# A linear-attention, mixture-of-experts and projection kernel: w3, q and k given turned, keys in reverse order, three rows of w3 folded together, scores by the whole array with zeros in the keys' tile

**Profiler page.** One profiled execution on the slowest core, in us unless ns is written; L12 is line 12 of the kernel. 1 busy time (PEld: TensorE's weight loads), 2 busy tenths in 40 slices (PEclk: granted clock), 3 DMA queues, 4 the chain that ended last, 5 costly groups with the idle time before them and its releaser, 6 DMA issues.

```text
span 866.9 us, 10303 instructions
## 1 busy us (share of the span) xinstructions
PE 849.0 (98%) x4048; PEld 693.7 (80%) x4048; DVE 270.9 (31%) x414; ACT 186.4 (22%) x317; POOL 159.2 (18%) x238
## 2 busy tenths in 40 slices
PE   7996999999999999999999999999999999999998
PEld 5885888888888888888888888888888888888886
DVE  4224564232323232323232323242423212211212
ACT  4233552111232111122111132121233111111111
POOL 7704474000242000143000143000043100000000
PEclk9997999999999999999999999999999999999999
DMA  8646855000123000123000123000020000100101
GB/s 268 183 48 152 214 124 158 0 13 1 38 72 110 0 12 0 36 73 109 0 12 0 28 81 97 13 1 0 13 85 1 0 1 1 48 0 0 49 0 49
DMA packets 76580, 45.28 MB, mean 52 GB/s; under 512 B 40072, under 2 KB 67208, under 8 KB 76552
## 3 DMA queue, kind: packets, MB, share of 16 engines
q1 hardware_dynamic: 76392, 44.86, 19.0%
q10 hardware_dynamic: 160, 0.02, 0.0%
HBM read 40.66 MB, written 4.22 MB: 52 GB/s over the span
## 4 chain that ended last, share of the span: by engine, by line
PE 90%; POOL 4%; DMA 3%; issue 1%; DVE 1%; ACT 0%; SPq 0%; POOLq 0%; DVEq 0%
PE bank L833 45%; PE bank L851 10%; PE bank L856 10%; PE bank L852 10%; DMA pow_scratch<-pw_pad 3%; PE bank L916 2%; PE bank L915 2%; PE bank L920 2%; PE bank L776 2%; PE bank L797 1%; PE bank L803 1%; POOL part L373 1%; POOL err L374 1%; PE bank L763 1%; PE bank L815 1%
## 5 line engine op out<-in xcount | busy, mean ns | idle before, releaser
L833 PE MATMUL bank<-xh,uph 128*128 128x512 f32 (+1 forms) x480 | 187.6, 391 | 0.0
L833 PE MATMUL bank<-xh,upl 128*128 128x512 f32 (+1 forms) x480 | 187.3, 390 | 0.0
L833 PE MATMUL bank<-xl,uph 128*128 128x512 f32 (+1 forms) x480 | 187.3, 390 | 0.0
L429 ACT ACTIVATE hidh<-hid 128x512 fp32r<-128x512 f32 x120 | 75.8, 632 | 492.1 <-DVE hid L648 425.5
L648 DVE SCALAR_TENSOR_TENSOR hid<-bank,pb 128x512 f32<-128x512 f32 x96 | 66.3, 691 | 293.7 <-PE bank L833 292.0
L851 PE MATMUL bank<-hidh,dnh 128*128 128x512 f32 x384 | 152.5, 397 | 0.0
L852 PE MATMUL bank<-hidh,dnl 128*128 128x512 f32 x384 | 150.0, 391 | 0.0
L389 POOL TENSOR_TENSOR upl<-raw,uph 128x512 fp32r<-128x512 f32 (+1 forms) x40 | 51.6, 1290 | 438.9 <-ACT uph L429 438.9
L547 DVE TENSOR_TENSOR hidl<-hid,hidh 128x512 fp32r<-128x512 f32 x120 | 83.9, 700 | 83.7 <-ACT hidh L429 83.7
L833 PEld LDWEIGHTS bank<-xh,uph 128*128 128x128 f32 x480 | 90.1, 188 | 20.3
L833 PEld LDWEIGHTS bank<-xl,uph 128*128 128x128 f32 x480 | 90.1, 188 | 19.8
(11 more groups left out here) (90 smaller groups left out, 719.5 us busy)
## 6 DMA issues: line engine op xcount, KB each, us to landing
raw<-in_moe_w SPq DMA_DIRECT2D x80, 256.0 KB, 3.1
w_raw<-in_moe_w SPq DMA_DIRECT2D x7, 512.0 KB, 3.9
q_in<-in_q SPq DMA_DIRECT2D x12, 256.0 KB, 3.9
k_in<-in_k SPq DMA_DIRECT2D x12, 256.0 KB, 4.0
v_in<-in_v SPq DMA_DIRECT2D x12, 256.0 KB, 3.0
pb<-route_scratch SPq DMA_DIRECT2D x12, 256.0 KB, 3.3
out<-fin SPq DMA_DIRECT2D x12, 256.0 KB, 2.1
wo_raw<-in_moe_w_out SPq DMA_DIRECT2D x3, 512.0 KB, 7.3
```

The costliest lines, as they stand in the source:

```text
L429: return nc.scalar.activation(dst, src, ACT.Copy)
L833: last = mm(bank[:, :], x, y, start=kt == 0 and i == 0, stop=kt == KT - 1 and i == 2)
```

**Old kernel.**

- median of 3 runs: 868.25 us (868.02 to 868.3)
- span of the profiled execution, first to last instruction: 866.9 us
- outside that span, against the median: 1.35 us
- PE busy: 849.0 us (98%), 4048 matmuls
- PEld busy: 693.7 us (80%)
- DVE, ACT, POOL busy: 270.9, 186.4, 159.2 us
- bytes moved by DMA: 45.28 MB, mean 52 GB/s

**Reference program.**

```python
def _attn_ref(q, k, v, lam):            # q, k, v: (2, 8, 768, 64); blocks of 64 positions
    Dmask = np.where(rel >= 0, lam[:, None, None] ** rel, 0.0)
    lam_pow = lam[:, None, None] ** (pos[None, :, None] + 1)
    for b in range(nb):
        intra = np.einsum('bhic,bhjc->bhij', qb, kb) * Dmask[None]
        intra = np.einsum('bhij,bhjd->bhid', intra, vb)
        inter = np.einsum('bhid,bhde->bhie', qb * lam_pow[None], kv_state)
        out[:, :, sl] = intra + inter
        kb_dec = kb * rev_pow[None]
        kv_state = lam_block * kv_state + np.einsum('bhsd,bhse->bhde', kb_dec, vb)

x = attn_out as (1536, 512)
x = sum_e p[:, e] * (relu(x @ moe_w1[e]) @ moe_w2[e])      # 4 experts, 512 -> 1024 -> 512
out = (((x @ w1) * (x @ w2)) @ w3) @ w_out                 # 512 -> 1024, 1024 -> 1024 -> 512
```

**Change tried.**

- **w3** is given turned by the host (`w3T`, per 128 rows, 2 KB to a partition), so PE makes no transposes for it; ACT and DVE split it straight from SBUF, in halves. All 8 rows of w3 have a place in SBUF, so its loads wait for nothing.
- **Three rows together**: rows 0 to 2 are folded at once, the loop over w_out's 8 tiles outside, the rows inside; rows 3 to 7 follow one by one. A row from the third on waits for an earlier row's low part (`fold_lo`).
- **q and k** are given turned; PE's `turn` and ACT's copies from it are gone. k is also given untransposed, for `k_dec`. Keys (and v with them) are in reverse order within a chunk, so that `decay` can be read from the 8 rows of powers themselves, which are now written once (8 x 256 numbers).
- **Scores**: the turned keys' tile has the other head's 64 rows at zero, and is the stationary tile; 8 matmuls of 128 columns replace 4 of 256. POOL zeroes the two tiles `kT` at the start. Even heads' scores are in one bank, odd heads' in another; `probs x v` takes the four even heads first, then the four odd ones.
- **Order**: the next chunk's scores stand ahead of `qs x state`; DVE masks the next chunk ahead of splitting this one's output. Outputs alternate between two banks. k, v, q and kT have 2 buffers each. `scale_q` reads q from SBUF where it read PSUM. Up-weights of the experts are given so that a partition's 2 KB are contiguous.

```diff
-            chain(nc.gpsimd.memset(ident[:, :], 0.0))
-            nc.gpsimd.affine_select(out=ident[:, :], in_=ident[:, :], compare_op=ALU.not_equal, fill=1.0,
-                                    base=0, pattern=[[-1, P]], channel_multiplier=1).then_inc(ident_ready, 1)
...
-            nc.gpsimd.memset(qz[:, :, :, :], 0.0)
-            nc.gpsimd.memset(state[:, :, :, :], 0.0).then_inc(zeros_ready, 1)
+            nc.gpsimd.memset(state[:, :, :, :], 0.0)
+            nc.gpsimd.memset(kT[:, :, :, :, :], 0.0).then_inc(zeros_ready, 1)
...
-            sp.dma_start(pow_d[:, :, 0:ROW], pw_pad[:, :].unsqueeze(1).to_broadcast([H, P, ROW])).then_inc(pow_out, 16)
+            sp.dma_start(pow_d[:, :], pw_pad[:, :]).then_inc(pow_out, 16)
             sp.wait_ge(pow_out, 16)
-            sp.dma_start(decay[:, :, :], bass.AP(pow_d.tensor, P - 1, [[ROW, P], [head, H], [1, P]])
+            sp.dma_start(decay[:, :, :], bass.AP(pow_d.tensor, 0, [[1, P], [ROW, H], [1, P]])
...
+            for i in range(2, NCH):
+                sp.wait_ge(scored, 2 * (i - 1))
+                load_chunk(i, "kT")
+                sp.wait_ge(q_scaled, scalings(i - 2))
+                load_chunk(i, "q")
+                if i % NT < NT - 1:
+                    sp.wait_ge(k_decayed, updates(i - 2))
+                    load_chunk(i, "k")
+                sp.wait_ge(attended, i - 1)
+                sp.wait_ge(kv_done, updates(i - 2))
+                load_chunk(i, "v")
...
-            turn_row(0, 0, 1, halves=True)
-            with pe.Fori(0, FT // 2 - 1) as g:
-                for j in range(2):
-                    fold(2 * g + j, j, lambda: turn_row(2 * g + j + 1, 1 - j, g + j + 1))
-            fold(FT - 2, 0, lambda: turn_row(FT - 1, 1, FT // 2))
+            for m in range(FT):
+                for row in range(TOGETHER):
+                    fold_step(row, m)
+            for row in range(TOGETHER, FT):
+                pe.wait_ge(fold_lo, row - TOGETHER + 1)
+                for m in range(FT):
+                    if row == FT - 1 and m == FT // 2:
+                        scores(0)
+                    fold_step(row, m)
...
+            def scores(i):
+                s = i % 2
+                pe.wait_ge(kT_ld[s], 32 * (i // 2 + 1))
+                pe.wait_ge(qT_ld[s], 16 * (i // 2 + 1))
+                for p in range(HP):
+                    for r in range(2):
+                        last = mm(ps[2 + r][:, p * P:(p + 1) * P], kT[:, s, p, r, :], qT_in[:, s, p, :],
+                                  start=True, stop=True)
+                        if p == HP - 1:
+                            last.then_inc(scored, 1)
...
-                    for h in range(H):
-                        if h % HP == 0:
-                            pe.wait_ge(probs_ready, 2 * (b * NT + n) + h // HP + 1)
-                        p, r = divmod(h, 2)
-                        rows = slice(r * D, (r + 1) * D)
-                        last = mm(ps[4][rows, p * P:(p + 1) * P], v_in[:, n % 3, h * D:(h + 1) * D],
-                                  probs[:, h, :], start=p == 0, stop=n == 0, skip_group_check=True)
+                for r in range(2):
+                    pe.wait_ge(probs_ready, 2 * i + r + 1)
+                    rows = slice(r * D, (r + 1) * D)
+                    for p in range(HP):
+                        h = 2 * p + r
+                        last = mm(bank[rows, p * P:(p + 1) * P], v_in[:, i % 2, h * D:(h + 1) * D],
+                                  probs[:, h, :], start=p == 0, stop=n == 0, skip_group_check=True)
...
+            for i in range(NCH):
+                n = i % NT
+                last = outputs(i)
+                if n == 0:
+                    last.then_inc(attended, 1)
+                if i < NCH - 1:
+                    scores(i + 1)
+                if n >= 1:
+                    from_state(i).then_inc(attended, 1)
+                if n < NT - 1:
+                    update(i)
...
-                nc.vector.tensor_tensor(qs[:, n % 2, :, :], ps[0][:, :].rearrange("p (a i) -> p a i", a=HP),
+                nc.vector.tensor_tensor(qs[:, i % 2, :, :], qT_in[:, i % 2, :, :],
                                         q_pow[:, :, :], ALU.mult).then_inc(q_scaled, 1)
```

More of the change, by code:

```diff
@@ L215, in _, with k_loads, decays @@
+        def k_loads(i):
+            return sum(j % NT < NT - 1 for j in range(i % 2, i + 1, 2))
+        def decays(i):
+            b, n = divmod(i, NT)
+            return b * (NT - 2) + min(n, NT - 2)
         @block.sync
         def _(sp):
[L217 to L223, removed]
@@ L456, in unit_high @@
+            for r in range(FT - ROWS, FT):
+                fold_high(r)
             def unit_high(kind, f, slot, loads):
@@ L819, in _, with fold_step @@
-            turn(0, 0)
-            fold(FT - 1, 1, lambda: scores(0, 0))
-            with pe.Fori(0, B - 1) as b:
-                attention(b, False)
-            attention(B - 1, True)
+            def fold_step(row, m):
+                if m % 4 == 0:
+                    pe.wait_ge(row_lo, row_count(row, m // 4))
+                pe.wait_ge(wo_lo, m + 1)
+                ms = slice(m * P, (m + 1) * P)
+                for i, (x, y) in enumerate(split3((w3h[:, row % ROWS, ms], w3l[:, row % ROWS, ms]),
+                                                  (dnh[:, m, :], dnl[:, m, :]))):
+                    last = mm(fold_bank(row)[:, :], x, y, start=m == 0 and i == 0, stop=m == FT - 1 and i == 2)
+                if m == FT - 1:
+                    last.then_inc(fold_done, 1)
@@ new lines, in from_state, with update @@
+            def from_state(i):
+                pe.wait_ge(q_scaled, scalings(i))
+                pe.wait_ge(state_ready, updates(i - 1))
+                for p in range(HP):
+                    last = mm(out_bank(i)[:, p * P:(p + 1) * P], state[:, p, :, :], qs[:, i % 2, p, :],
+                              start=False, stop=True, skip_group_check=True)
+                return last
+            def update(i):
+                pe.wait_ge(k_decayed, updates(i))
+                for h in range(H):
+                    p, r = divmod(h, 2)
+                    last = mm(kv_bank[r * D:(r + 1) * D, p * D:(p + 1) * D], k_dec[:, h, :],
+                              v_in[:, i % 2, h * D:(h + 1) * D], start=True, stop=True)
+                last.then_inc(kv_done, 1)
@@ L826, in up @@
+            pe.wait_ge(fold_lo, FT)
             def up(bank, slabs, f, cols, done):
```

517 lines of the change are left out of this document (249 added, 268 removed).

**Predicted.** PE bound the kernel, its long stretch delayed by the late tables' pause and lowered clock. Attention from 57.4 plus 58.3 starts that stretch at 115.7, 18.4 sooner: 866.9 - 18.4 = 848.5, plus 1.35 gives 849.8 us; range 844.5 to 856.

**Outcome.** Change in run time: -2.1%.

The changed kernel takes 849.12 us (median of 4 runs, 848.57 to 851.33), the kernel before 868.27 (868.02 to 868.73): a ratio of 0.9785, 95% interval 0.9771 to 0.9799. The prediction was 849.8. The profiled execution took 849.13, 1.83 more than its span of 847.3, at a mean granted clock of 1.00.

What follows compares the result with a forecast made beforehand.

Steps and rivals of the forecast that it cites:

- The fold: Fold of w3 ahead of attention: first matmul about 5.9, 192 matmuls 44.0, end at 55.6 us instead of 64.19.
- The tables: POOL's powers ready at 49.6, each subtraction costing POOL 0.38; write 2.2, then 5.6 to attention at 57.4 us.
- both of my bounds: Table's write to HBM: between 2.1 us (write of `out`) and 5.7 (scattered write of `route_scratch`); 2.2 taken.
- The clock: PE's clock rises near 12 us and stays up through a 1.8 us pause before attention, avoiding the old 2.8 loss.
- One chunk: Attention chunk on PE: 5.18 us instead of 5.48, with `probs x v` at 1.78, 0.76 more than before.
- Waits in attention: Attention over 12 chunks: 1.0 us for the ends and short waits, within 58.3 in all.
- POOL held for the whole of a subtraction: Rival, POOL's powers: 0.6 instead of 0.38 us per subtraction, tables 3.5 later, 856 in all; 8 in 100.
- `probs x v` going two at a time whatever the order: Rival, attention: order of heads would not matter, 9.1 us less, 841 in all; 7 in 100.
- The fold didn't hide the tables: Refers to the rival, start of attention: tables hidden by the fold, PE doesn't pause, 848.0 us; 15 in 100.
- The slow write: Rival, table's write to HBM: nearer 5.7 us and the clock falls, 856, or 853 at half that delay; 12 in 100.
- the slow table read: Rival, reading `decay` by 1024 pieces from 8 KB: a load of 25 us would give 874; 3 in 100.
- the last term: Whole run: the median of the runs lies 1.35 us above the profiled span.

Runs made afterwards that it cites:

- experiment 3: Changed kernel with 8 more DVE subtractions ahead of the routing sums, both inputs in SBUF, results unused: 854.09 us.
- experiment 4: Changed kernel with 8 more DVE subtractions, each reading one of its two inputs from a PSUM bank: 848.49 us.
- experiment 2: Changed kernel with the large table put back, every row of powers written 128 times and decay read from there: 872.73 us, 1.005 of the kernel before.
- experiment 6: Changed kernel with `probs x v` taking heads 0, 1, 2, ... in turn, after waiting for both masks: 851.22 us.
- experiment 7: Changed kernel with the next chunk's q and kT loads issued ahead of this chunk's k and v, q first: 851.53 us.
- experiment 8: Changed kernel with a semaphore of its own for the load of `decay`: 847.79 us, 0.9763 of the kernel before.
- experiment 9: Changed kernel with a separate semaphore for `decay` and loads per chunk in the order v, q, kT, k, weight piece: 847.14 us.
- experiment 10: Changed kernel with separate `decay` semaphore, loads ordered v, q, kT, k, weight piece, and `probs x v` heads in turn in 9 of 12 chunks: 846.06 us.
- experiment 1: Kernel before with only the small table: keys and values reversed within a chunk, powers written once: 857.96 us, ratio 0.9877.
- experiment 5: Changed kernel with row 0 of w3 folded alone at first instead of rows 0 to 2 together: 850.78 us.

**Why the prediction came out right.**

Where each step stands, against what was measured in the profiled execution:

| step | predicted | measured |
|---|---|---|
| first matmul of the fold | 5.9 | 5.85 |
| clock rises | near 12 | 11.8 |
| end of the fold | 55.6 | 54.72 |
| powers ready | 49.6 | 50.08 |
| write of the table | 2.2 | 1.30 |
| end of the write to first `probs x v` | 5.6 | 5.8 |
| attention begins | 57.4 | 57.20 |
| one chunk without waits | 5.18 | 4.86 |
| work of the 12 chunks | 57.3 | 54.4 |
| ends and waits in attention | 1.0 | 3.1 |
| attention | 58.3 | 57.6 |
| long stretch | 732.7 | 732.5 |
| run's time above the span | 1.35 | 1.83 |

- **The fold** ended 0.9 sooner: the wait of 0.6 that I allowed for row 1 was 0.06 (its matmul starts at 7.33), the one of 0.4 for row 3 was 0.3, and 192 matmuls at the upper level take 43.7 us and not 44.0. It changes nothing, as the tables come later.
- **The tables.** The loss of POOL was 0.38 per subtraction in the prediction, 0.40 in the trace (POOL's small operations took 6.4 us more in all than before the change, for 16 more subtractions), 0.37 in experiment 3. The rule of the Trainium skill, SBUF — State Buffer, "Who interferes with whom", is confirmed in kind by experiments 3 and 4: two inputs in SBUF hold POOL, one in PSUM does not. In size, POOL gets one operation in between every time, so it loses 0.37 and not the whole 0.61 of each. The write was 1.30, below both of my bounds: 8 pieces of 1 KB are quicker than any write that the trace of before shows. The errors nearly cancel: +0.5 for the powers, -0.9 for the write, +0.2 behind it.
- **The clock** has a mean of 1.0 in all four runs; in the profiled one it stayed up after a pause of 2.49 us. The prediction held a pause of 1.8; the real margin is thinner than that suggests, since at 3.56 us the clock fell in one kernel and not in another. That it rose near 12, as forecast, was in part luck: in experiments 2 to 4 and 6 to 10, whose PE program is the same up to the pause, the spacing of the matmuls fell to 0.23 us at 9.7 to 12.9, and the fold ended at 53.71 to 55.39. With a fold that ends at 53.7 the same tables leave a pause of 3.5.
- **One chunk** is 0.32 below the forecast. Nearly all of it is `probs x v`, 1.47 from start to start and not 1.78: the direction was right (records of one half are 0.109 us apart in the single records too, as forecast from the earlier trace rows) but where the halves meet, the first odd record starts while 3 even ones are still to come, which saves 0.37 instead of 0.1. The 0.1 for the change of tiles is there: from the last record of `probs x v` (67.61) to the first of the scores (67.81) are 0.20 us instead of 0.109. And 1.75 - 0.1 + 0.1 is 1.75, not the 1.78 of the prediction. The Trainium skill, TensorEngine Tiling (Array Packing), "Key Properties", has tiles at different positions running at once; the trace of experiment 6 agrees, with 16 records in 1.05 us.
- **Waits in attention** were the weakest term: I took 1.0 for ends and short waits and found 3.1 (q 2.06, k_dec 0.78, state 0.29). "On SP behind it stand kT, q and k of the next chunk, which have a chunk more" counted the queue's order and not its length: ahead of q come v, a weight piece and two loads of kT, 0.4 + 0.4 + 1.2 us of issuing, and q then needs about 4.3 us to land. The work of the chunks, 2.9 us less than forecast, hid this error.
- **Rivals.** POOL held for the whole of a subtraction fell, by the trace and by experiment 3. `probs x v` going two at a time whatever the order fell: experiment 6 shows that the order decides. Its price of 9.1 us was too high even as arithmetic of PE alone (5.9 measured), and most of that comes back as waits. The fold didn't hide the tables: they came 2.5 us after it. The slow write and the slow table read didn't occur (1.30 us; `q_pow` was read in 3.81 where it was 3.55).

The span was forecast 1.2 us too long (848.5 against 847.3): attention began 0.2 sooner and was 0.7 shorter, and the long stretch was 0.2 shorter (the rest is rounding). 0.5 of this came back through the last term, as a run takes 1.83 us more than its span and not 1.35. Single terms were off by up to 2.9 us in both directions: the mechanisms were right, the closeness is partly luck.

What stays open: the run of 851.33 among the changed kernel's four. Its mean granted clock is 1.0, where a fall that cost 1.5 us shows as 0.997 (experiment 7), so a fall of the clock doesn't explain it, and there is no trace of it. Open too is what makes the clock fall in one execution of a kernel and not in the next, and what each part of the change behind the 8 us of experiment 1 is worth by itself.

**What to carry to other kernels.**

When two engines' chains meet at one point (here the fold and the tables), cost both to that point: the fold's saving was worth nothing with the old table (experiment 2), and the small table alone was stopped by the old fold (experiment 1). A semaphore shared by several loads makes the first user wait for the last of them; splitting it took 1.0 us off the way from the table's write to attention. Before speeding up an engine whose buffers, loads and masks are on time only just, list the lead of each: here most of what PE saved per chunk came back as waits (experiment 6: 4.2 us more, of which 1.8 for masks, 1.3 for q's loads, 0.6 for `k_dec`, 0.5 for the state). And where a pause of the matmul engine stands near the length at which the clock has fallen, look at the mean clock of every run before a median is explained by the trace of one.

**What the runs showed of the hardware that I had not expected.**

- **PE starts records of the second half before the first half's are done**, though they stand behind them in its program. In the `probs x v` of 66.34 the single records start 0.109 us apart at both ends, but from 66.79 to 67.17 two such series interleave, mostly 0.052 and 0.057 apart: by that spacing (a record doesn't name its half) the first odd one starts while 3 even ones are still to come.
- **A write of 8 x 1 KB to HBM is done in 1.30 us**, from issue to semaphore, against 23.17 for 1 MB in pieces.
- **The clock's fall is not set by the length of the pause alone**: after 3.56 us it fell in experiment 7, with PE already back at work, and stayed in experiment 5. In the other profiled executions it stayed after pauses up to 2.86 us and fell in those of 5.81, 7.89 and 24.74.
- **The clock's rise moves between executions**: with the same program up to there, the matmuls' spacing fell to 0.23 us at 9.7 to 12.9, and the fold's end moved by 1.7 us with it and with the first matmul's start (5.7 to 6.6).
- **A subtraction with one PSUM input leaves POOL alone**, 188 ns against 520 with both inputs in SBUF, though both keep DVE busy for 0.61 us.
